# Output of the first two attention units from products of 64 rows, shared breaks, and a ring of ten that takes raw weights

**Profiler page.** One profiled execution on the slowest core, in us unless ns is written; L12 is line 12 of the kernel. 1 busy time (PEld: TensorE's weight loads), 2 busy tenths in 40 slices (PEclk: granted clock), 3 DMA queues, 4 the chain that ended last, 5 costly groups with the idle time before them and its releaser, 6 DMA issues.

```text
span 1361.4 us, 26618 instructions
## 1 busy us (share of the span) xinstructions
PE 1332.6 (98%) x10589; PEld 1130.9 (83%) x10589; DVE 862.2 (63%) x1698; ACT 569.1 (42%) x1063; POOL 282.6 (21%) x270
## 2 busy tenths in 40 slices
PE   5799999999999999999999999999999999999999
PEld 5778788988888898888898888899888889888888
DVE  6985856966664966565785665595656477333385
ACT  1435356832333741414762323474141476111185
POOL 4766762003331001313000324000132000000000
PEclk9999999999999999999999999999999999999999
DMA  7399788766566656565656656755655465655552
GB/s 230 103 347 307 261 287 290 290 230 225 184 223 224 201 191 219 189 222 191 233 186 202 208 191 218 242 176 193 224 192 180 163 222 186 213 199 191 189 189 87
DMA packets 104683, 289.23 MB, mean 212 GB/s; under 512 B 9936, under 2 KB 64304, under 8 KB 104560
## 3 DMA queue, kind: packets, MB, share of 16 engines
q1 hardware_dynamic: 104128, 287.22, 62.8%
q10 hardware_dynamic: 432, 0.31, 0.1%
HBM read 242.61 MB, written 42.52 MB: 209 GB/s over the span
## 4 chain that ended last, share of the span: by engine, by line
PE 92%; POOL 3%; DVE 2%; issue 2%; DMA 1%; ACT 0%; SPq 0%; DVEq 0%; POOLq 0%; ACTq 0%
PE bank L816 15%; PE bank L817 14%; PE bank L818 14%; PE bank L847 9%; PE bank L848 9%; PE bank L849 9%; PE bank L874 5%; PE bank L872 5%; PE bank L873 5%; PE bank L710 3%; PE bank L768 1%; PE bank L688 1%; PE bank L730 1%; PE bank L740 1%; PE bank L754 1%
## 5 line engine op out<-in xcount | busy, mean ns | idle before, releaser
L1048 ACT ACTIVATE HH<-GG 128x512 fp32r<-128x512 f32 x192 | 121.1, 631 | 606.3 <-PE bank L849 463.3
L816 PE MATMUL bank<-XB,RG 128*128 128x512 f32 x864 | 344.2, 398 | 3.7 <-ACT RG L1040 3.4
L817 PE MATMUL bank<-XB,RG 128*128 128x512 f32 x864 | 338.7, 392 | 0.0
L818 PE MATMUL bank<-XB,RG 128*128 128x512 f32 x864 | 338.4, 392 | 0.0
L1293 DVE SCALAR_TENSOR_TENSOR GG<-bank,PB 128x512 f32<-128x512 f32 x192 | 134.6, 701 | 318.0 <-PE bank L818 318.0
L847 PE MATMUL bank<-HH,RG 128*128 128x512 f32 x576 | 224.3, 389 | 0.2 <-DVE HL L1299 0.2
L848 PE MATMUL bank<-HH,RG 128*128 128x512 f32 x576 | 224.2, 389 | 0.0
L849 PE MATMUL bank<-HL,RG 128*128 128x512 f32 x576 | 224.1, 389 | 0.0
L1497 POOL TENSOR_TENSOR KU<-KU,TOT 128x256 f32<-128x256 f32 x80 | 61.5, 796 | 677.7 <-PE bank L710 677.7
L816 PEld LDWEIGHTS bank<-XB,RG 128*128 128x128 f32 x864 | 162.1, 188 | 41.1 <-ACT RG L1040 3.5
L818 PEld LDWEIGHTS bank<-XB,RG 128*128 128x128 f32 x864 | 162.2, 188 | 34.8
(11 more groups left out here) (121 smaller groups left out, 1687.5 us busy)
## 6 DMA issues: line engine op xcount, KB each, us to landing
RG<-scratch SPq DMA_DIRECT2D x240, 768.0 KB, 4.3
scratch<-RG SPq DMA_DIRECT2D x48, 768.0 KB, 5.0
VS<-vp SPq DMA_DIRECT2D x11, 768.0 KB, 5.8
WS<-w SPq DMA_DIRECT2D x32, 192.0 KB, 3.4
PB<-probs SPq DMA_DIRECT2D x6, 1024.0 KB, 8.5
AU<-qka SPq DMA_DIRECT2D x11, 512.0 KB, 5.3
R<-qka SPq DMA_DIRECT2D x11, 512.0 KB, 5.5
KU<-qka SPq DMA_DIRECT2D x11, 512.0 KB, 5.4
```

Of the source, the lines that this page charges most:

```text
L816: nc.tensor.matmul(out, w1(g, 0, kt), x_part(m, 0, kt), start=(kt == order[0]), stop=False)
L817: nc.tensor.matmul(out, w1(g, 0, kt), x_part(m, 1, kt), start=False, stop=False)
L818: last = nc.tensor.matmul(out, w1(g, 1, kt), x_part(m, 0, kt), start=False, stop=(kt == order[-1]))
L1048: nc.scalar.activation(HH[:, h_slot(g)], GG[:, h_slot(g)], ACT.Copy).then_inc(high, 1)
```

**Starting point.**

- time, median of 3 runs: 1365.77 us (1365.39 to 1366.83)
- profiled execution: 1363.26 us, its span 1361.4 us
- busy, share of the span: PE 98%, weight loads 83%, DVE 63%, ACT 42%, POOL 21%
- PE by slices of a 40th of the span: 5 and 7 tenths in the first two, 9 or more in all others; granted clock 9 or more throughout
- first expert product on PE: starts at 62.72 us
- PE idle as recorded, 60 to 240 us: 3.4 us ahead of the first product, then 1.9, 1.2, 0.3 and 0.2 us
- PE idle as recorded, 300 us to the end: none that is named
- DMA engines: 62.8% of the span on the main queue; 289.23 MB, mean 212 GB/s

**Reference program.**

```python
# per head, q, k, v, alpha: (4, 8, 768, 48); state 48x48, starts at 0
state = alpha[:, :, t, :, None] * state + einsum('bhd,bhe->bhde', k[:, :, t], v[:, :, t])
y[:, :, t] = einsum('bhd,bhde->bhe', q[:, :, t], state)
# tokens then hold all heads: x is (3072, 384)
p = domain_probs / (domain_probs.sum(-1, keepdims=True) + 1e-09)          # 4 experts
x2 = sum over e of p[:, e:e+1] * (maximum(x @ w1[e], 0) @ w2[e])          # w1 (384, 1024), w2 (1024, 384)
h = x2 @ w_in                                                            # (384, 2048)
out = (h - tanh(h)) @ w_out                                              # (2048, 384)
```

**Modification.** Units 0 and 1 no longer join their scores with the queries and carry states into the value tile for products of 128 rows. Their output is added up in PSUM from products of 64 rows, scores with values first and states with queries after it; their keys are turned by 64-row products with the identity and laid by ScalarE alone. Their paired scores are computed for all 64 queries instead of the 32 that are kept. The diagonal of unit u + 1 is made in the break in which unit u attends. Raw weights are loaded into the places of the ring's low parts; the ring grows from eight to ten, a slot is split three ahead and loaded five ahead. Loads of values and of the first weights wait for levels of scores. The core of the diff:

```diff
-RING = 8
-STAGES = 4
+RING = 10
 LEAD = 4
+FIRST_SPLITS = 8
+SPLIT_AHEAD = 3
+LOAD_AHEAD = 5
 RW = 4 * DM
-FIRST_STEP = 4
-STAGGER = 13
-DIAGONAL, SCORES, TURN, DELTAS, STATES, CARRY, ATTEND, X_OUT, MOVE = 0, (2, 5, 7), 9, 10, 11, 12, 13, 14, 15
+FIRST_STEP = 5
+STAGGER = 12
+DIAGONAL, SCORES, TURN, DELTAS, STATES, ATTEND, X_OUT, MOVE = 0, (2, 5, 7), 9, 10, 11, 12, 13, 14
...
-        WS = [place(f"WS{n}", RW // 2) for n in range(STAGES)]
+        RAW = [lend(f"RAW{n}", 3 * DM, f"RG{n}", RW, DM) for n in range(RING)]
+        QB = place("QB", UW)
+        ST = place("ST", (2 * UC + 1) * PG * D)
...
-        if u < UNITS and (u == AHEAD) <= s - first < STEPS:
+        if u < UNITS and DIAGONAL < s - first < STEPS:
             out.append((u, s - first))
+            if s - first == ATTEND and u + 1 < UNITS:
+                out.append((u + 1, DIAGONAL))
     return out
 
 
 def slot_of(u, step):
-
+    if step == DIAGONAL:
+        return slot_of(u - 1, ATTEND)
...
+            def load_values_first(u):
+
+                b, r = divmod(u, UPB)
+                dst = VS[own(u)][:, :].rearrange("p (a odd n) -> p a odd n", odd=2, n=UC * VW)
+                src = v_d[b * PG:b * PG + PG, :, r * UC * VW:(r + 1) * UC * VW]
+                src = src.rearrange("(a odd) p n -> p a odd n", odd=2)
+                sp.dma_start(dst[:, :, 0], src[:, :, 0]).then_inc(v_in[own(u)], 16)
+                for half in range(2):
+                    sp.dma_start(dst[CH * half:CH * half + CH, :, 1],
+                                 src[CH * (1 - half):CH * (2 - half), :, 1]).then_inc(v_in[own(u)], 16)
+
...
+            def scored_level(u, level):
+
+                sp.wait_ge(filled[own(u)], filled_at(u, 3 + 2 * level))
+
             def stage(g):
-                if g >= STAGES:
-                    sp.wait_ge(w_low, g - STAGES + 1)
-                ws = WS[g % STAGES]
-                done = staged[g % STAGES]
+                if g >= RING:
+                    wait_used(sp, g - RING)
+                    sp.wait_ge(saved[g % RING], 16 * saves_of(g))
+                one, two = raw(g)[:, 0, :], raw(g)[:, 1, :]
+                done = staged[g % RING]
...
-            for u in range(AHEAD):
-                load_values(u)
-            for g in range(STAGES):
-                stage(g)
+            sp.wait_ge(prob_laid, 1)
+            sp.dma_start(probs_d, PT[0:E * NTB * TT, :]).then_inc(prob_saved, 16)
+            scored_level(1, 0)
+            load_values_first(0)
+            scored_level(0, 1)
+            load_values_first(1)
+            scored_level(1, 1)
+            stage(0)
+            scored_level(0, 2)
+            stage(1)
+            scored_level(1, 2)
+            stage(2)
+            scored_level(0, 3)
+            stage(3)
+            sp.wait_ge(prob_saved, 16)
+            probs(0)
             attention(0, SCORES[1])
             attention(0, SCORES[1] + 1)
+            stage(4)
             attention(0, TURN + 1)
-            sp.wait_ge(prob_laid, 1)
-            sp.dma_start(probs_d, PT[0:E * NTB * TT, :]).then_inc(prob_saved, 16)
-            sp.wait_ge(prob_saved, 16)
-            probs(0)
-            for g in range(2):
-                stage(g + STAGES)
             move_first()
-            for g in range(2, LEAD):
-                stage(g + STAGES)
+            for g in range(5, RING):
+                stage(g)
             attention(0, ATTEND + 1)
-            for g in range(LEAD):
-                save(g)
             for m in range(NTB):
                 for s in range(SLOTS):
                     g = m * SLOTS + s
                     for u, step in units_at(m, s):
                         attention(u, step)
-                    if m == 0 and g + LEAD < SLOTS:
-                        if g + LEAD + STAGES < SLOTS:
-                            stage(g + LEAD + STAGES)
-                        save(g + LEAD)
-                    elif SLOTS <= g + LEAD < NTB * SLOTS:
-                        refill(g + LEAD)
+                    if RING <= g + LOAD_AHEAD < SLOTS:
+                        stage(g + LOAD_AHEAD)
+                    elif SLOTS <= g + LOAD_AHEAD < NTB * SLOTS:
+                        refill(g + LOAD_AHEAD)
+                    if g < SLOTS:
+                        save(g)
...
-                _, second = halves(paired_queries(u), PAIRED[level])
-                n = PW // PAIRED[level]
                 for m in range(2 * UC):
                     for k in range(2):
                         c = (m // UC * 2 + k) * UC + m % UC
                         for o, keys, q in crossed(u, c, k):
-                            last = nc.tensor.matmul(fill_bank(u, 2 + 2 * level + k)[o, m * PW:m * PW + PW], keys,
-                                                    second[q, c * n:c * n + n, :], start=True, stop=True)
+                            last = nc.tensor.matmul(fill_bank(u, 2 + 2 * level + k)[o, m * CH:m * CH + CH], keys,
+                                                    paired_queries(u)[q, c * CH:c * CH + CH], start=True, stop=True)
...
+            def turn_first(u):
+
+                pe.wait_ge(keys_up[own(u)], levels_of(u))
+                bank_free(u, 14)
+                bank_free(u, 15)
+                for m in range(2 * UC):
+                    for k in range(2):
+                        c = (m // UC * 2 + k) * UC + m % UC
+                        for o, keys, q in crossed(u, c, k):
+                            last = nc.tensor.matmul(fill_bank(u, 14 + k)[o, m * CH:m * CH + CH], keys, ident[q, q],
+                                                    start=True, stop=True)
+                        if m == 2 * UC - 1:
+                            last.then_inc(filled[own(u)], 1)
...
+            def attend_scores(u):
+                pe.wait_ge(picked[own(u)], picks(u) + 2 + 2 * NL)
+                bank_free(u, 18)
+                bank_free(u, 19)
+                for m in range(UC):
+                    for a in range(PG):
+                        c = a * UC + m
+                        for hh in range(2):
+                            last = nc.tensor.matmul(y_first(u, a, m, hh), values_of(u, a, m, hh),
+                                                    SC[own(u)][token_rows(u, a, hh), c * CH:c * CH + CH],
+                                                    start=(m == 0 and a < 2), stop=False)
+                last.then_inc(scored[own(u)], 1)
+
+            def attend_states(u):
+                pe.wait_ge(rotated[own(u)], NL)
+                pe.wait_ge(stated[own(u)], stated_at(u, states_in(u)))
+                pe.wait_ge(scored[own(u)], 1)
+                for a in (1, 3, 0, 2):
+                    for m in range(UC):
+                        if not has_past(u, m):
+                            continue
+                        c = a * UC + m
+                        for hh in range(2):
+                            q = state_rows(u, a, hh)
+                            last = nc.tensor.matmul(y_first(u, a, m, hh), state_slot(u, m)[q, a * D:a * D + D],
+                                                    paired_queries(u)[q, c * CH:c * CH + CH], start=False,
+                                                    stop=(m == UC - 1 and a >= 2))
+                    if a >= 2:
+                        last.then_inc(filled[own(u)], 1)
...
+                pe.wait_ge(w_low, 1)
                 for i in range(n):
-                    nc.tensor.matmul(out[:, 0:P], ident[:, :], ident[:, :], start=True, stop=True)
+                    nc.tensor.matmul(out[:, :], RG[0][:, 0:P], RG[0][:, 0:TB], start=True, stop=True)
...
-            turn(0, 0)
-            turn(0, 1)
-            turn(1, 0)
-            turn(1, 1)
+            turn_first(0)
             deltas(0)
+            turn_first(1)
             deltas(1)
-            keep_clock(bank[7], 8)
-            attend(0, 0)
-            attend(0, 1)
-            attend(1, 0)
-            attend(1, 1)
+            attend_scores(0)
+            attend_scores(1)
+            attend_states(0)
+            attend_states(1)
+            keep_clock(bank[1], 6)
             diagonal(AHEAD)
-            pe.wait_ge(stated[1], stated_at(1, states_in(1)))
-            keep_clock(bank[4], 6)
+            keep_clock(bank[1], 6)
...
+            def lay_first(u, n):
+                act.wait_ge(filled[own(u)], filled_at(u, 14 + n))
+                src = fill_bank(u, 14 + n)[:, :].rearrange("p (a m d) -> p a m d", a=2, d=CH)[:, :, :, 0:D]
+                dst = KJ[own(u)][:, :].rearrange("p (a odd m d) -> p a odd m d", odd=2, m=UC, d=CH)[:, :, n, :, 0:D]
+                nc.scalar.activation(dst, src, ACT.Copy).then_inc(laid[own(u)], 1)
+
+            def hand_over():
+
+                act.wait_ge(stated[own(1)], stated_at(1, UC))
+
+                def odd_pairs(u, c):
+                    return state_slot(u, c).rearrange("p (b odd d) -> p b odd d", odd=2, d=D)[:, :, 1, :]
```

(160 more changed lines are left out.)

150 lines of the change are left out of this document (64 added, 86 removed).

**Predicted.** TensorE was taken to bound the kernel from its first expert product, at 62.72 us, to the end. An earlier start (3.5 us), wider score products (1) and fewer breaks (2) summed to 6.5 us, giving 1359 us, range 1352 to 1365.

**After the run.** Run time stayed within half a per cent, up by 0.47%.

The changed kernel takes 1372.2 us (median of 5 runs, 1369.76 to 1372.67) against 1366.05 us (5 runs, 1365.39 to 1366.83): ratio 1.0047, 95% interval 1.0035 to 1.0059. It is slower by about 6 us. The profiled execution took 1369.76 us, its span is 1368.0 us against 1361.4 us.

A forecast was written before the change was run, and what follows sets the result against it.

The forecast's parts named there:

- an earlier first product: At the start: attend matmuls end at 53.2 instead of 56.7 us, giving 3.5 us; wider paired-score products give 1 us more.
- fewer breaks: In TensorE's stream after the first product: nine diagonals move into existing breaks, giving about 2 us.
- the sum: Over the whole kernel: 3.5 + 1 + 2 = 6.5 us gained, to 1359 us.
- The strongest way to slower: First 48 slots: raw weights wait for ring slots, splits three ahead; starving TensorE by three slots gives 1371 us; slower 0.11.
- The early part: Units 0 and 1: no joins or carries, half the copies, on ScalarE; states end at 52 instead of about 53.4 us.

**Why the prediction was wrong.**

The forecast was 1359 us, by 4.5 us from an earlier first product and 2 us from fewer breaks. The kernel took 1372.2 us against 1366.05 us before. Three steps failed: the sum put nothing for VectorE's work in the shared breaks and for the shorter lead of the splits, where 7.6 us were lost; the first product came 0.63 us earlier and not 4.5; and the breaks gave about 1 us and not 2.

**The main cause of the slower time** lies in slots 29 to 37 of the first block, where TensorE arrives 8.7 us later than before, 1.1 us of it the diagonal that was moved there. It has two parts. First, the rotation of the next even unit (VectorE's multiplications of its queries by tabulated factors) now stands on VectorE in the break behind slot 29, in front of slot 30's scale (VectorE's step that takes a product out of PSUM), while GpSimd still tabulates for a later unit and splits weights. Two multiplications take 3.01 us there and 1.25 us in block 1, TensorE waits 1.86 us for the low part of a hidden tile, and slots 29 to 32 lose 3.0 us besides the moved diagonal; 0.70 us of it is a wait of slot 31 for GpSimd's split, which goes with the lead. Second, with splits three ahead VectorE splits slots 35 and 36 only behind the cubes (its steps of the last layer's function) of slots 32 and 33, TensorE waits for them (0.77 and 1.80 us), and its clock then falls to 1.2 GHz for some 3 us; slots 34 to 37 lose 4.5 us. With splits four ahead and the rotation moved to slot 6 of its own block, both together, the stretch costs 1.9 us instead of 8.7 and the kernel takes 0.9994 (0.9982 to 1.0005) of the time before, where the change as made takes 1.0047. Splits four ahead alone left 1.0032, the rotation alone 1.0007; loads six slots ahead, which would have cured late weights, left TensorE's waits in this stretch as they were.

**The strongest way to slower was named, and given too small a chance.** The prediction said that splitting three ahead might starve TensorE, and put 12 us and a chance of 0.11 on slower. The mechanism happened; its size was 4.5 us. What decides it could be read from the kernel before, by the order of VectorE's queue: a split is issued behind the cube of a slot, the one behind the cube of slot 32 + f being now for slot 32 + f + 3. Its first two such splits:

```profile
223.71 0.95 DVE L1343 TENSOR_TENSOR RG<-WS,RG 128x768 fp32r<-128x768 f32 x1
227.83 0.94 DVE L1343 TENSOR_TENSOR RG<-WS,RG 128x768 fp32r<-128x768 f32 x1
```

They end 7.3 and 9.05 us after the products of slots 32 and 33 start (217.35 and 219.72 us). TensorE starts slots 33 to 36 there 2.4, 2.05, 2.04 and 2.04 us after the slot before, so with a lead of three it wants slot 35 after 6.5 us and slot 36 after 6.1 us, both before the split has ended. With the lead of four it wants slot 36 after 8.5 us and slot 37 after 10.4 us, and both splits are ready. The prediction looked at raw weights that wait for a place in the ring, and not at this order.

**The shared break was counted as a gain on TensorE alone.** The prediction took nine breaks at 0.2 us, 2 us. From the start of block 1 to that of block 4 TensorE's distance to the kernel before shrank from 8.43 to 7.75 us, that is 0.23 us per block of two merged breaks, or 0.11 us each: half of what was forecast, and about 1 us for nine. What was left out is the work that goes with a diagonal on VectorE, the rotation, which moved along with it, for unit 4 from slot 4 of block 1 with GpSimd idle to the end of the first block, where GpSimd tabulates and splits weights. In blocks 1 to 3, where GpSimd is done by then, the rotation stands in the same break, and slots 29 to 32 give only the 1.1 us of the diagonal. The Trainium skill, "SBUF — State Buffer", section "SBUF: two separate sides", says that VectorE and GpSimd share a pair of SBUF ports under an exclusive lock, so that an operation with two SBUF inputs and a GpSimd operation that reads SBUF block each other. By that rule the rotation takes longer only beside GpSimd; the trace agrees, 3.01 against 1.25 us for two multiplications of the same form. No run took GpSimd's work away from beside the rotation, so that GpSimd is the reason is argued from these times and not shown by an experiment.

**The earlier first product did not come.** States end at 53.3 us, as before (53.5), not at 52; the products with states end at 57.98 us, not at 53.2, and the first product starts at 62.09 us, 0.63 us earlier than before. The early part was right and more: the last VectorE raise of unit 1's keys starts at 39.62 us instead of 42.72, and the way from the last state product to the first expert product shrank from 6.0 us to 4.1 us. It was lost in between, on TensorE itself:

```profile
38.04 0.86 PE L806 MATMUL bank<-R2b,KUb 64*64 64x64 f32 x44 [1.50 <-issue]
38.69 0.26 PE L828 MATMUL bank<-ident,KU 64*64 64x64 f32 x2
38.73 0.22 PE L806 MATMUL bank<-R2b,KUb 64*64 64x64 f32 x2
38.75 1.15 PE L828 MATMUL bank<-ident,KU 64*64 64x64 f32 x62
41.13 0.40 PE L843 MATMUL bank<-VS,KJ 64*48 64x48 f32 x17 [1.24 <-DVE SC L1314]
44.73 1.13 PE L843 MATMUL bank<-VS,KJ 64*48 64x48 f32 x44 [3.21 <-issue]
```

This is TensorE of the changed kernel in the middle of the deltas of unit 0. Waits without a releaser come 44 + 2 + 2 + 62 + 17 = 127 products apart, and again after 126 at 29.80, 33.35 and 38.04 us. They stand inside runs of the same product, so no other engine's result is missing; the spacing speaks for the fetch of TensorE's own code, which no row names. The stretch by time, columns as in the window view (clock, DMA share and GB/s at the end):

```profile
40.00:45.00 5.00, 0.66 (x29) 0.57 (x33) 1.64 (x5) 0.73 (x2) 4.57 (x3) 0.75 1.07 314
45.00:50.00 5.00, 3.99 (x176) 3.83 (x172) 2.61 (x14) 2.28 (x4) 1.37 (x2) 0.50 0.05 15
```

The held-back loads keep the DMA engines full (1.07) while TensorE stands, and after this idle time its granted clock is 0.50, the 1.2 GHz level, for the next 5 us of products. Before, the DMA share from 40 to 50 us was 0.28, and the longest wait at the deltas was 1.10 us, in front of a group's first product. The kernel before has a wait inside a run as well, 2.88 us at 29.10 us, but none behind 37 us. With the loads of two slots and the probabilities kept out of this stretch, the wait at the same instruction was 0.47 us instead of 2.87; with the values and the first four slots' weights no longer held back, a wait of 4.25 us stood at 32.42 us instead. Neither made the kernel faster (1.0012 against 0.9994 with the two edits of the first block in both, and 1.0050 against 1.0047 without them), since the moves or the scores then ran late. The change makes 208 products more in all (10797 against 10589), which by this spacing is one or two more such waits, and the prediction had no term for them. The Trainium skill, "Runtime: NRT & Kernel Launch", section "Instruction fetch mechanics", says that an engine's code is refilled in blocks of 256 instructions, a cost mostly hidden. The spacing agrees, as 126 or 127 products with a weight load each come to about 253 instructions; that it is hidden does not hold in this stretch, where the waits at these places are 0.6 to 3.2 us.

**What stays open.** With the rotation alone moved, the median gained about 5.5 us by the ratios while its trace, the slowest of ten runs, shows 2.1 us. And the executions with the same start have their first product between 61.92 us (splits four ahead) and 64.89 us (loads six ahead), with a longest wait of this kind between 2.9 and 4.8 us, so part of the spread of runs may be the start's; by how much was not measured.

**What to carry to other kernels.**

When work is moved into a break that exists, follow what each engine does for it, and look at who works beside it there: a merged break was cheaper for TensorE by 0.11 us and dearer for VectorE by a rotation in front of the next slot. When a lead is cut by one, look for the place where the consumer runs fastest: at 4.1 us per slot a lead of three cost waits of 0.73 us at most, and where the first four last-layer slots follow each other at 2.05 us it cost 1.80 us and the clock. In a start made of small products, count them, and find their waits without a releaser: here an earlier result on VectorE was worth little, since TensorE stood at such waits beside bulk loads.

**What the runs showed of the hardware.**

- After a wait of 1.80 us, TensorE's 512-column products step by 0.43 us instead of 0.23 us for about 3 us; after waits of 3.33 and 0.78 us close to each other, for about 6 us. The wait of 1.80 us so cost about 1.5 us more than its length (some 3 us of products at half the rate). A wait of this length is not always followed by a fall: with loads six slots ahead the same wait of 1.80 us was not, nor in the kernel before one of 1.89 us at 151.18 us.
- Inside runs of small products TensorE stands without a releaser 126 or 127 products apart, or at twice that where one such place shows no wait (252 products in the kernel before, from 29.10 to 36.67 us). The same wait was 0.47 us with the DMA share at 0.36 from 40 to 45 us, and 2.87 to 4.24 us with it at 1.07 to 1.09.
- The diagonal's 64 products and 64 paired scores with 64 contiguous columns (1.16 us at full clock) are not dearer than 64 paired scores with 32 strided columns (2.17 us at 39.89 us of the kernel before, also at full clock).
